# Output products of the second MLP spread two, two and two over a pair's steps, with VectorE's order changed to match

**Profiler page.** The page is one execution under the profiler, slowest core; times in us unless marked ns, Lnnn a source line. Parts: engine busy times, 40 slices in busy tenths (PEclk is TensorE's granted clock), DMA queues, the critical chain, the costliest instruction groups (busy, mean ns, idle before and its releaser), DMA issues.

```text
span 958.8 us, 18422 instructions
## 1 busy us (share of the span) xinstructions
PE 933.7 (97%) x6835; PEld 887.6 (93%) x6835; DVE 732.9 (76%) x1187; ACT 477.9 (50%) x971; POOL 292.4 (31%) x328
## 2 busy tenths in 40 slices
PE   7899999999999999999999899999999999999998
PEld 7789999999999999999999899998999998899997
DVE  5898794877967769667549877898877888866665
ACT  6665444444444444444464656445556445444441
POOL 4797210002200011000065272275372275233300
PEclk9999999999999999999999999999999999999999
DMA  8962322113311033020221322221522222322201
GB/s 169 236 159 42 88 51 48 25 33 85 67 29 43 9 96 63 20 52 1 63 87 44 113 73 73 81 79 61 196 82 66 84 67 66 126 73 67 67 23 66
DMA packets 157264, 71.23 MB, mean 74 GB/s; under 512 B 92900, under 2 KB 146680, under 8 KB 157176
## 3 DMA queue, kind: packets, MB, share of 16 engines
q1 hardware_dynamic: 153032, 69.03, 26.9%
q10 hardware_dynamic: 4144, 1.03, 0.7%
HBM read 60.60 MB, written 9.44 MB: 73 GB/s over the span
## 4 chain that ended last, share of the span: by engine, by line
PE 79%; DVE 9%; POOL 5%; issue 4%; ACT 2%; DMA 1%; SPq 0%; DVEq 0%; ACTq 0%
PE banks L1565 21%; PE banks L1512 19%; PE banks L1497 18%; PE banks L1626 12%; PE banks L1478 2%; PE banks L1462 2%; DVE pos L1185 2%; PE banks L1454 1%; PE banks L1449 1%; POOL wst_raw L746 1%; DVE g1lo L1192 1%; PE banks L1466 1%; PE banks L1483 1%; POOL wst_raw L744 1%; DVE wst L1225 1%
## 5 line engine op out<-in xcount | busy, mean ns | idle before, releaser
L1626 PE MATMUL banks<-wo,g 128*128 128x512 f32 x648 | 155.9, 393 | 4.2 <-DVE yacc L1279 4.1
L1565 PE MATMUL banks<-tops_front,wst 128*128 128x384 f32 x864 | 153.4, 335 | 0.5 <-DVE g2f L1259 0.5
L1565 PEld LDWEIGHTS banks<-tops_front,wst 128*128 128x128 f32 x864 | 149.9, 188 | 1.2 <-DVE g2f L1259 1.2
L1626 PEld LDWEIGHTS banks<-wo,g 128*128 128x128 f32 x648 | 120.5, 188 | 30.6 <-DVE yacc L1279 7.1
L1512 PE MATMUL banks<-g1hi,W_front 128*128 128x288 f32 x640 | 144.4, 302 | 1.4 <-DVE g1lo L1192 1.4
L1497 PE MATMUL banks<-xhi,W_front 128*128 128x288 f32 x640 | 140.0, 296 | 0.0
L1185 DVE SCALAR_TENSOR_TENSOR pos<-neg,coef,pos 128x288 f32<-128x288 f32 x128 | 76.8, 600 | 72.1 <-ACT neg L866 71.6
L1565 PE MATMUL banks<-tops_back,wst 128*128 128x384 f32 x648 | 118.8, 336 | 0.0
L1565 PEld LDWEIGHTS banks<-tops_back,wst 128*128 128x128 f32 x648 | 114.1, 188 | 2.8 <-ACT snap L926 0.2
L865 ACT ACTIVATE pos<-banks 128x288 f32<-128x288 f32 x128 | 52.0, 406 | 124.3 <-PE banks L1497 122.8
L1512 PEld LDWEIGHTS banks<-g1hi,W_front 128*128 128x128 f32 x640 | 106.8, 188 | 3.7 <-issue 1.6
(11 more groups left out here) (156 smaller groups left out, 1857.6 us busy)
## 6 DMA issues: line engine op xcount, KB each, us to landing
wst_raw<-in_moe_w_gate_dram SPq DMA_DIRECT2D x36, 256.0 KB, 3.3
wst_raw<-in_moe_w_val_dram SPq DMA_DIRECT2D x36, 256.0 KB, 4.2
wo_raw<-in_moe_w_out_dram SPq DMA_DIRECT2D x36, 256.0 KB, 4.6
x_scratch<-xbuf SPq DMA_DIRECT2D x8, 576.0 KB, 3.4
xn<-x_scratch SPq DMA_DIRECT2D x3, 1536.0 KB, 6.6
out_dram<-yacc SPq DMA_DIRECT2D x18, 256.0 KB, 2.1
vwin<-in_v_dram SPq DMA_DIRECT2D x90, 51.0 KB
W_raw<-in_moe_w_in_dram SPq DMA_DIRECT2D x16, 256.0 KB, 5.3
```

The costliest lines, as they stand in the source:

```text
L1565: last = pe.matmul(bank[:, 0:TH], w, x, start=starts and t + j == 0, stop=(t == 1 and j == 2), skip_group_check=not starts)
L1626: last = pe.matmul(y_b[r % 2][:, :], g, wo[n % 2][:, c, w, :], start=(c == 0 and j == 0), stop=(c == 1 and j == 2))
```

**Timings so far.**

| | before |
|---|---|
| time, median of 3 runs | 961.31 us (961.12 to 966.4) |
| profiled execution: time, span | 960.62 us, 958.8 us |
| granted TensorE clock, mean | 1.0 |
| PE (matmul) busy | 933.7 us, 97% |
| PEld (weight load) busy | 887.6 us, 93% |
| DVE (VectorE) busy | 732.9 us, 76% |
| ACT (ScalarE) busy | 477.9 us, 50% |
| POOL (GpSimd) busy | 292.4 us, 31% |
| PE share of the chain that ended last | 79% |
| DVE share of that chain | 9% |

**Task.**

```python
B, H, S, D = 4, 8, 576, 64                     # attention; 2304 tokens, d_model 512 behind it
out_d = sm_attn(q_d, k_d, v_d)                 # q, k, v averaged over 4 neighbours
out_up = np.repeat(out_d, 4, axis=2)
scores = np.where(abs(i - j) < 4, scale * q @ k.T, -1e9)
x = out_up + softmax(scores) @ v               # to (2304, 512)

h = x @ w_in                                   # 512 -> 2048
g = np.maximum(h, 0.0) + alpha * np.minimum(h, 0.0)
x = g @ w_leaky                                # 2048 -> 512

rms = np.sqrt(np.mean(x * x, axis=-1, keepdims=True) + 1e-06)
xn = x / rms * rms_g
g = xn @ w_gate                                # 512 -> 1536
silu = g * (1.0 / (1.0 + np.exp(-g)))
y = (silu * (xn @ w_val)) @ w_out              # 1536 -> 512
```

**Modification.** Four things change. TensorE puts two output products in front of each of the steps k = 4, 5 and 6, instead of three in front of k = 4 and three in front of k = 5. VectorE's order within a pair follows: `combine(n, 1)` comes ahead of the third sum, `product(n, 2)` ahead of the last two sums, and where a new block is next the first `weight_lo` comes behind the fourth sum. In the last block of the first MLP the two `weight_lo` of the first pair, at chunks 11 and 12, become four halves at chunks 11 to 14, the first two of them ahead of the chunk's own `chunk_lo`. In the blocks with attention, the second part of steps "B" (local maxima and their subtraction) and "F" (`normalise`) is moved behind the chunk's `chunk_lo`.

```diff
--- before.py
+++ after.py
@@ -107,7 +107,7 @@
 
 
     SQ0, SUM0, MS0, ROOT0, RINV0, SCALE0 = 1, 4, 6, 6, (7, 8), (9, 9, 10, 10)
-    WHI0, WLO0 = (8, 9), (11, 12)
+    WHI0, WLO0 = (8, 9), (11, 12, 13, 14)
     TOPS0 = {12: (0,), 13: (1,), 14: (2,), 15: (3,)}
     TOPS0_END = (4, 5, 6)
 
@@ -1106,7 +1106,7 @@
                     dve.wait_ge(s_exp, p + 1)
                     normalise(p, sums[:, buf, :, :], local, down)
 
-            def attention(b, h, kind, p, j):
+            def attention(b, h, kind, p, j, part=0):
                 n = unit(b, h, p)
                 sm, buf = probs_of(b, h, p)
                 local = sm[:, :, 0:LOCAL].rearrange("p e (w k) -> p e w k", k=KW)
@@ -1130,7 +1130,7 @@
                 if kind == "Q" or kind == "A" and j == FILLS - 1:
                     dve.tensor_reduce(qd[:, p % 2, 0:SDH], qT[:, p % 2, :].rearrange("p (s r) -> p s r", r=FACTOR),
                                       axis=AX.X, op=ALU.add).then_inc(s_qd, 1)
-                if kind == "B":
+                if kind == "B" and part == 0:
 
                     dve.wait_ge(s_filled["C"], n - 1)
                     dve.wait_ge(s_consts, 2 + NW)
@@ -1145,6 +1145,7 @@
                     dve.tensor_tensor(down, scores[:, :, LOCAL:SCORES],
                                       negmax[:, buf, :, WH:WH + 1].to_broadcast([QW, 2, SD]), ALU.add
                                       ).then_inc(s_drained["B"], 1)
+                if kind == "B" and part == 1:
                     dve.wait_ge(s_masked, n + 1)
                     dve.tensor_reduce(negmax[:, buf, :, 0:WH], local, axis=AX.X, op=ALU.max, negate=True
                                       ).then_inc(s_max0, 1)
@@ -1152,11 +1153,12 @@
                     dve.tensor_tensor(local, local,
                                       negmax[:, buf, :, 0:WH].unsqueeze(3).to_broadcast([QW, 2, WH, KW]), ALU.add
                                       ).then_inc(s_max, 1)
-                if kind == "F":
+                if kind == "F" and part == 0:
                     dve.wait_ge(s_expd, n - G + 1)
                     dve.tensor_reduce(sums[:, buf, :, WH:WH + 1], down, axis=AX.X, op=ALU.add).then_inc(s_sums, 1)
                     dve.wait_ge(s_exp, n + 1)
                     dve.tensor_reduce(sums[:, buf, :, 0:WH], local, axis=AX.X, op=ALU.add).then_inc(s_sums, 1)
+                if kind == "F" and part == 1:
                     dve.wait_ge(s_sums, 2 * n - 2 * G + 2)
                     normalise(n, sums[:, buf, :, :], local, down)
                 if kind == "D":
@@ -1224,6 +1226,14 @@
                 dve.wait_ge(s_wst_hi, 2 * n + m + 1)
                 dve.tensor_tensor(wst[n % 2][:, m, 1, :], wst_raw[n % 2][:, m, 1, :],
                                   wst[n % 2][:, m, 0, :].bitcast(f32), ALU.subtract).then_inc(s_wst_lo[m], 1)
+
+            def first_weight_lo(part):
+                m, own = part // 2, slice(part % 2 * WST // 2, (part % 2 + 1) * WST // 2)
+                dve.wait_ge(s_wst_hi, m + 1)
+                done = dve.tensor_tensor(wst[0][:, m, 1, own], wst_raw[0][:, m, 1, own],
+                                         wst[0][:, m, 0, own].bitcast(f32), ALU.subtract)
+                if part % 2:
+                    done.then_inc(s_wst_lo[m], 1)
 
             def out_lo(n):
                 dve.wait_ge(s_wo_hi, n + 1)
@@ -1304,8 +1314,6 @@
                     token_lo(i, 4)
                 combine(n, 0)
                 product(n, 0)
-                if p == 0 and i > 0:
-                    token_lo(i, 5)
                 if p == 2 and next_block:
                     norm_lo(i + 1)
                 if p == 3 and next_block:
@@ -1314,22 +1322,24 @@
                     norm_scale(i + 1, 0)
                     norm_scale(i + 1, 1)
                 y_sums(0, 1)
+                if p == 0 and i > 0:
+                    token_lo(i, 5)
                 if later_block:
                     token_lo(i + 1, 0)
                     token_lo(i + 1, 1)
-                    y_sums(2)
-                if more:
+                elif more:
                     weight_lo(n + 1, 0)
-                if not later_block:
-                    y_sums(2)
+                combine(n, 1)
+                y_sums(2)
                 if p == 0 and i > 0:
                     token_lo(i, 6)
-                combine(n, 1)
+                product(n, 1)
                 y_sums(3)
-                product(n, 1)
+                if later_block:
+                    weight_lo(n + 1, 0)
                 if more:
                     weight_lo(n + 1, 1)
-                if more:
+                    product(n, 2)
                     y_sums(4, 5)
                 if p == 3 and next_block:
                     norm_inverse(i + 1, 1)
@@ -1339,11 +1349,9 @@
                 if later_block:
                     token_lo(i + 1, 2)
                     token_lo(i + 1, 3)
+                out_lo(n)
                 if not more:
-                    out_lo(n)
-                product(n, 2)
-                if more:
-                    out_lo(n)
+                    product(n, 2)
 
             def first_mlp(b, half, group, then=None, start=False, last=False):
                 if start:
@@ -1360,21 +1368,30 @@
                         for t in (0, 2):
                             if SCALE0[t] == c:
                                 norm_scale(0, t)
+                        if c in WLO0[0:2]:
+                            first_weight_lo(WLO0.index(c))
                         for j in TOPS0.get(c - 1, ()):
                             token_lo(0, j)
                     chunk_lo(b, half, c)
+                    finish_steps(group, 2 * c + 1)
                     if last:
                         for t in (1, 3):
                             if SCALE0[t] == c:
                                 norm_scale(0, t)
-                        if c in WLO0:
-                            weight_lo(0, WLO0.index(c))
+                        if c in WLO0[2:4]:
+                            first_weight_lo(WLO0.index(c))
                 if last:
                     for j in TOPS0[C1 - 1] + TOPS0_END:
                         token_lo(0, j)
                 else:
                     split_x(*group)
                 acc_out(b, half, last)
+
+            def finish_steps(group, s):
+                if group is not None:
+                    for step in steps[group[1]][s]:
+                        if step[0] in "BF":
+                            attention(*group, *step, part=1)
 
             def run_steps(group, then, s):
                 if group is not None:
@@ -1635,15 +1652,10 @@
                     up2(n, k, 1)
                 if p == 2 and i + 1 < NB2:
                     norm(i + 1)
-                if n > 0:
-                    for t in range(3):
-                        down2(n - 1, t)
-                up2(n, 4, 0)
-                up2(n, 4, 1)
-                if n > 0:
-                    for t in range(3, YT if n + 1 < NP else 4):
-                        down2(n - 1, t)
-                for k in (5, 6):
+                for k in (4, 5, 6):
+                    if n > 0 and (k < 6 or n + 1 < NP):
+                        for t in range(2 * k - 8, 2 * k - 6):
+                            down2(n - 1, t)
                     up2(n, k, 0)
                     up2(n, k, 1)
                 if n + 1 == NP:
```

**Forecast.** TensorE was taken to bound the kernel, with gains only where it waits for VectorE. The sum was 961.3 - 2.5 - 1.0 - 0.7 = about 957.1 us, range 953.5 to 961.5.

**Effect.** Change in run time: +0.6%.

The kernel after takes 969.45 us (median of 4 runs, 968.34 to 970.3), the kernel before 962.61 us (median of 4, beside them). The ratio is 1.006, with a 95% interval of 1.0033 to 1.0087: slower by about 7 us. The profiled execution of the kernel after took 970.3 us. First the page after: the span and the granted TensorE clock in 40 equal slices (tenths of full speed).

What follows compares the result with a forecast made beforehand.

Steps and rivals of the forecast that it cites:

- A granted clock of 1.0: Whole kernel: TensorE, busy 97% of the span at full clock, bounds it; only its waits can be won, at most 9.6 us.
- The attention's reordering: Woven attention of the first MLP: reordering lets the activation's lo part come sooner, shortening TensorE's earliest wait; 0.7 us saved.
- The last block: Last block of the first MLP: weight halves stand where VectorE idles for ScalarE; the wait moves more than it goes; 1 us saved.
- The changes of block: Two changes of block: groups of two and earlier sums remove most of 4.1 us of waits, part returning later; 2.5 us saved.
- The way to the other side: All 17 pairs: later last products delay out weights, some 0.3 us wait each, 5.1 us less 4.2 gained; about 962.2 us.

**Why the prediction was wrong.**

It said 957.1 us, 953.5 to 961.5, faster within 1%. Measured was 969.45 us against 962.61: slower by 0.6%. The main cause: in the first block of the first MLP that carries attention, the reordering of VectorE gathers TensorE's waits into one long one, and TensorE then runs at half its clock for some microseconds. With that reordering taken back in this block alone, the kernel took 964.06 us, 5.4 us less, and within its uncertainty the time of the kernel before (ratio 1.0008, 0.9986 to 1.0029). The second cause is the pairs: their new order cost 2.7 us in the second MLP (424.7 for 422.0 us in the profiles, at a clock of 1.00). So the term of the reordering was 5.4 us of cost in place of 0.7 saved, that of the changes of block about 2.7 of cost in place of 2.5 saved, and that of the last block next to nothing in place of 1.0 saved.

- **"A granted clock of 1.0", and so nothing to lose but waits.** This step put the clock at nothing, and it failed. The profiled execution of before happened to have a full clock; over 48 more executions of that kernel it was 0.996 on average, and span x (1 - clock) was 3.7 us. In the kernel after it was 8.0 us. The profile after shows the clock at 0.50, the lower of its two levels (1.2 for 2.4 GHz), from about the end of TensorE's waits of 3.97 us (until 55 us) and 2.92 us (until 537 us), and partly at 84 to 92 us behind one of 1.74 us. That these waits favour the fall was shown by matmuls of no use put in their place: the profile has a clock of 1.00 there, and every run a higher mean clock (0.994 to 1.000) than any run of the kernel after (0.991 to 0.993). The falls come in some executions of the kernel before too, at the same places; the change makes them more. How much of the 5.4 us is clock stays open. With the first woven block as before, span x (1 - clock) fell by 4.9 us, from 8.0 to 3.1; but at the same mean clock of 0.993 one execution of each kernel still took 967.39 and 969.12 us, 1.7 us apart. The rest would be the waits themselves. The useless matmuls don't decide it: they took time of their own, and with them the kernel took 966.83 us, not clearly less than without. The Trainium skill, page "TensorE: Matmul & The Clock Gate", section "What's actually happening", says that the clock knows two levels only, and that the slow stretch at the start of one and the same kernel comes out longer or shorter from run to run; the rows of 0.50 and 1.00 agree with the first, and the second is seen here in the middle of the kernel, where clocks of 0.989 to 1.000 stand beside one program.

- **The attention's reordering, counted as 0.7 us saved.** This term missed by the most. The wait for the lo part did go (1.37 us at 45 us). But VectorE had next to no idle time there, so TensorE only came sooner to the next thing that VectorE owed it, an emptied bank, and stood 3.97 us in place of 1.73. Made alone, the reordering cost 4.8 us (966.55 against 961.75). In the six later woven blocks it costs nothing that was seen: from the end of the first to the end of the seventh the kernel before took 473.80 - 97.45 = 376.4 us by the chain, the kernel after 479.04 - 103.26 = 375.8 us.

- **The last block, counted as 1 us saved.** The waits of 2.46, 1.39 and 0.31 us, 4.2 in all, became 0.30 and 2.92, 3.2 in all, which looks like the forecast. But the clock fell at the long one, and only for that is the third wait missing: with the first woven block as before, the clock stayed at 1.00 here, the waits were 0.30, 2.92 and 0.78 us, 4.0 in all, and the block took 63.1 us for 63.0 before. So the wait moved and hardly went, and in the profile after, with the low clock, the block took 64.8 us. The halves alone moved the time by nothing that can be measured (ratio 1.0003, 0.9988 to 1.0018).

- **The changes of block, counted as 2.5 us saved.** They cost: the waits of the pairs went from 4.6 to 6.9 us, the second MLP took 2.7 us longer in the profiles, and the pairs' change alone was 3.1 us slower. No fall of the clock is in this stage. The prediction had VectorE as the limit there; it overlooked that the new order puts the fourth sum behind a product that waits 3.70 us for ScalarE. With the sum and a weight part ahead of that product the waits fell from 7.0 to 3.7 us, and the second MLP took 421.3 us in the profile, less than the 424.8 us of the pairs alone; over all runs the time did not show it (medians of 964.61 and 964.82 us).

- **The way to the other side, some 0.3 us of waiting in each of 17 pairs**, was wrong in its mechanism: a pair without a change of block took 22.92 for 22.85 us, with no wait in it.

The attention's reordering, the halves and the pairs' change, each made alone, add up to 4.8 + 1.4 + 3.1 = 9.3 us, more than the whole costs; they are not independent, and each median is uncertain by a microsecond or two. Not tried: which of the two moved parts, the maxima or the normalising, makes the first woven block worse. Nor does any run part the price of the long wait from that of the clock behind it.

**What to carry to other kernels.**

Where the engine that feeds TensorE has no idle time, moving one of its results forward moves another back, and two short waits can become one long one; count the longest wait that the new order makes, not the sum alone. Look at the granted clock beside each wait, and at the clocks of several executions, before a profile's full clock is taken for granted: here one profiled execution hid that the same kernel takes 961.1 us at its high mean clocks and 966.4 us at its low ones (medians), and the change made a low one the rule (0.991 to 0.993 in all four runs). And cut the two traces at the same marks of the program: that parted the 2.7 us of the pairs, which no clock explains, from the rest. A wait that is gone from a trace with a low clock need not be gone at full clock.

**What was not expected of the hardware.**

The fall of the clock doesn't follow from the length of one wait. In the kernel before, waits of 2.46 and 1.39 us within 6 us left it at 1.00, while in the profile of the pairs' change alone the same wait, 2.48 us there, was followed by 0.50; with the first woven block as before, a wait of 2.9 us in the last block left it at 1.00 too; in the kernel after, one of 1.74 us was followed by 0.50, while with the reordering alone one of 1.77 us at the same place left it at 1.00. Three profiled executions fell between 20 and 40 us, where their programs don't differ from the others. Beside this spread (959.67 to 968.59 us for the kernel before in 48 runs), differences of two or three microseconds needed ten runs and more to show. Nor is a low clock always time lost: that fall behind the wait of 2.48 us left the block as long as before (63.0 us), and TensorE's waits in that block came to 2.7 us for 4.2.
